# Attention, MoE and routing kernel: router columns moved into the rows of w_out, the opening and the border reordered

**Profiler page.** How to read it: one execution, slowest core, us unless ns; L and a number is a source line. 1 busy time by engine, 2 the same in 40 slices (tenths; PEclk the granted TensorE clock), 3 DMA queues, 4 the chain that set the end, 5 groups by cost and what they waited for, 6 DMA issues and landing times.

```text
span 1026.8 us, 20085 instructions
## 1 busy us (share of the span) xinstructions
PE 979.1 (95%) x5694; PEld 787.4 (77%) x5695; DVE 515.2 (50%) x1227; ACT 441.6 (43%) x805; POOL 302.7 (29%) x653
## 2 busy tenths in 40 slices
PE   5779999999999999999989999999999999999995
PEld 2557777777787777887868788888888888888884
DVE  2658665766766756777754722243252523422221
ACT  3536466655655555655652422242252423322221
POOL 2754222222232212355562212212122211222111
PEclk9879999999999999999999999999999999999998
DMA  9402232211233211521104831134151421111110
GB/s 340 164 11 83 83 93 94 85 64 61 92 103 93 84 42 43 192 56 53 31 32 128 310 107 41 41 96 159 41 204 43 162 92 41 41 41 45 47 41 31
DMA packets 64761, 92.63 MB, mean 90 GB/s; under 512 B 42945, under 2 KB 45121, under 8 KB 64705
## 3 DMA queue, kind: packets, MB, share of 16 engines
q1 hardware_dynamic: 55584, 61.96, 18.8%
q0 software_dynamic: 9120, 29.97, 8.6%
HBM read 70.37 MB, written 21.54 MB: 90 GB/s over the span
## 4 chain that ended last, share of the span: by engine, by line
PE 89%; POOL 3%; issue 2%; DVE 2%; ACT 2%; DMA 1%; SPq 0%; POOLq 0%; ACTq 0%; DVEq 0%
PE ps L1448 20%; PE ps L1542 19%; PE ps L1621 19%; PE ps L1455 8%; PE ps L1513 7%; PE ps L1522 3%; PE ps L1484 3%; PE ps L1563 2%; PE ps L1423 2%; PE ps L1441 2%; PE ps L1403 2%; POOL w_scaled L466 1%; PE ps L1412 1%; POOL w_sum L468 1%; DMA qb<-y_sorted 1%
## 5 line engine op out<-in xcount | busy, mean ns | idle before, releaser
L1542 PE MATMUL ps<-w_out,zr 128*128 128x512 f32 x864 | 226.1, 406 | 2.5 <-ACT w_out L654 2.5
L1448 PE MATMUL ps<-W,xr 128*128 (+1 forms) x912 | 219.4, 396 | 4.3 <-POOL small L604 2.8
L1621 PE MATMUL ps<-W,zr 128*128 (+1 forms) x912 | 217.2, 394 | 0.7 <-ACT zr L877 0.4
L1448 PEld LDWEIGHTS ps<-W,xr 128*128 128x128 f32 x912 | 169.5, 189 | 39.0 <-DVE xr L1202 2.8
L1621 PEld LDWEIGHTS ps<-W,zr 128*128 128x128 f32 x912 | 168.4, 188 | 34.9 <-DVE yb L1219 0.7
L1542 PEld LDWEIGHTS ps<-w_out,zr 128*128 128x128 f32 x864 | 153.1, 188 | 40.1 <-issue 6.9
L1202 DVE TENSOR_TENSOR xr<-ps,xr 128x512 fp32r<-128x512 f32 x39 | 27.0, 691 | 166.8 <-ACT xr L866 166.7
L871 ACT ACTIVATE hbuf<-ps 128x1024 f32<-128x1024 f32 x38 | 39.0, 1027 | 166.2 <-PE ps L1448 159.2
L480 POOL TENSOR_TENSOR small<-half 128x1 f32<-128x1 f32 x78 | 17.3, 221 | 315.4 <-DVE yb L1219 190.2
L877 ACT ACTIVATE zr<-ps 128x512 fp32r<-128x512 f32 x76 | 41.3, 595 | 155.2 <-PE ps L1455 155.2
L1219 DVE TENSOR_SCALAR yb<-ps,gate 128x512 f32<-128x512 f32 x38 | 28.5, 751 | 114.6 <-PE ps L1621 113.9
(11 more groups left out here) (224 smaller groups left out, 1411.9 us busy)
## 6 DMA issues: line engine op xcount, KB each, us to landing
raw_e<-w_exp SPq DMA_DIRECT2D x48, 512.0 KB, 5.5
qb<-y_sorted POOLq DMA_DIRECT2D x40, 257.0 KB, 3.0
vb<-v_t SPq DMA_DIRECT2D x16, 640.0 KB, 5.3
kb<-k_t SPq DMA_DIRECT2D x16, 576.0 KB, 4.3
qb<-q_t SPq DMA_DIRECT2D x144, 64.0 KB, 2.8
y_sorted<-pad SPq DMA_DIRECT2D x8, 257.0 KB, 3.5
raw_in<-w_moe SPq DMA_DIRECT2D x4, 512.0 KB, 9.8
raw_out<-w_moe SPq DMA_DIRECT2D x4, 512.0 KB, 8.3
```

The costliest lines, as they stand in the source:

```text
L1448: mm = nc.tensor.matmul(dst, lhs[:, a, k * P:(k + 1) * P], rhs(b, cols), start=(first and n == 0), stop=(last and n == 2))
L1542: mm = nc.tensor.matmul(y_ps, zr[:, a, k * P:(k + 1) * P], w_out[:, b, k * D:(k + 1) * D], start=(n == 0), stop=(n == 3 * KF - 1))
L1621: mm = nc.tensor.matmul(y_ps, zr[:, a, k * P:(k + 1) * P], of(b, KD * F + k * D), start=(n == 0), stop=(n == 3 * KF - 1))
```

**Timings so far.**

| what | value |
|---|---|
| time, median of 3 runs | 1030.32 us |
| the profiled execution | 1028.5 us, its span 1026.8 us |
| granted clock of TensorE, mean | 0.986 |
| busy share of PE, DVE, ACT, POOL | 95%, 50%, 43%, 29% |
| idle of PE, 0 to 100 us of the span | 29.0 us |
| idle of PE, 100 to 900 us | 5.9 us |
| idle of PE, 900 to 1027 us | 12.9 us |
| matmuls of the down product (L1542) | 864, 226.1 us |
| matmuls of the logits (L1563), transpositions of the logits (L1569) | 576, 23.2 us; 36, 9.7 us |

**Computes.**

```
p_packed = softmax(p k^T / 8) v                 # batch 8, heads 8, 576 rows, head size 64, 32 packed rows
x  = softmax(q p_packed^T / 8) p_packed         # as 4608 tokens x 512
h  = x @ w_in                                   # 512 -> 1024
s  = h * softmax(h)
ln = (s - mean(s)) / sqrt(var(s) + 1e-6) * g_ln
y  = ln @ w_out                                 # 1024 -> 512
logits = y @ w_gate                             # 8 experts
e, gate = argmax(logits), softmax(logits)[e]
out[token] = gate * relu(y @ w1[e]) @ w2[e]     # 8 experts, 512 -> 1024 -> 512
```

**Change tried.** The logits were a product of their own: 16 matmul records of `wog` with a third copy of z (`zraw`), a copy, and a transposition per tile. Now `wog` is split in high and low parts and stored as 8 more columns in each block of w_out. As 520 columns don't fit in a bank, each down matmul becomes two, 264 and 256 columns, into banks 4 and 5, with the same stationary operand. `zraw` goes; z's low part is taken from PSUM. Tile 0 gets its logits from a product of its own over 8 columns (24 matmuls). In the loop the order of PE, ACT and DVE changes with the banks: M's banks are 2 and 3, scores are in bank 6, and the choice of expert of a tile comes one turn later.

In the opening, units are taken in pairs (`k_scores(0)`, `k_scores(1)` first); the mean of w_out's rows was 15 GpSimd operations and one matmul, and is now 8 float32 matmuls of 512 columns; the gate weights go through one bank in two halves; the first down product runs as two halves of 256 columns. At the border the 8 stores of padding rows are split over two queues, and the tables that give each tile's rows come before those that give its expert; the expert loop takes `e_relu` and `e_x_hi`/`e_x_lo` one step ahead.

```diff
+HD = D // 2
+WH = HD + E
+WO = 2 * WH
...
-        w_out = sb("w_out", [P, 2, KF * D], F32R, at=w_at + 2 * half)
+        w_out = sb("w_out", [P, 2, KF, 2, WH], F32R, at=w_at + 2 * half)
...
+        y_halves = ps[:, 4:6, 0:HD]
+        lg_ps = ps[:, 4, HD:WH]
...
-            for e in range(E):
+            for e in range(0, E, 2):
...
-            def sum_rows(k):
-                if k == 0:
-                    nc.gpsimd.tensor_scalar(w_sum[:], raw_out[:, 0, :], gln[:, 0:1], None, ALU.mult).then_inc(rows_summed, 1)
-                else:
-                    nc.gpsimd.tensor_scalar(w_scaled[:], raw_out[:, k, :], gln[:, k:k + 1], None, ALU.mult).then_inc(rows_scaled, 1)
-                    nc.gpsimd.tensor_tensor(w_sum[:], w_sum[:], w_scaled[:], ALU.add).then_inc(rows_summed, 1)
+            def gains():
+                po.wait_ge(small_weights_in, 32)
+                nc.gpsimd.tensor_scalar(g_mean[:], gln[:].unsqueeze(2).broadcast_to([P, KF, P]), 1.0 / F, None,
+                                        ALU.mult).then_inc(gains_set, 1)
...
-            def out_mean():
-                pe.wait_ge(rows_summed, KF)
-                nc.tensor.matmul(ps[:, 4, :], ones_f[:], w_sum[:], start=True, stop=True).then_inc(mean_done, 1)
+            def out_mean(n):
+                pe.wait_ge(out_raw_in[n], 16)
+                for k in (2 * n, 2 * n + 1):
+                    mm = nc.tensor.matmul(y_ps, g_mean[:, k, :], raw_out[:, k, :], start=(k == 0), stop=(k == KF - 1))
...
-            def z_raw(t):
-                nc.scalar.activation(zraw[:].rearrange("p (a b) -> p a b", a=2), t_ps, ACT.Copy).then_inc(z_raw_done, 1)
-            def copy_lt(t):
-                nc.scalar.activation(lt[:], l_ps[:, LT0:LT0 + P], ACT.Copy).then_inc(logits_copied, 1)
...
-                nc.vector.tensor_tensor(zr[:, 1, :], zraw[:], zr[:, 0, :].bitcast(F32), ALU.subtract).then_inc(z_lo_done, 1)
+                nc.vector.tensor_tensor(zr[:, 1, :].rearrange("p (a b) -> p a b", a=2), t_ps,
+                                        zr[:, 0, :].bitcast(F32).rearrange("p (a b) -> p a b", a=2),
+                                        ALU.subtract).then_inc(z_lo_done, 1)
...
-            def y_down(t, first, last):
+            def y_down(t, first, last, h=None):
...
-                    mm = nc.tensor.matmul(y_ps, zr[:, a, k * P:(k + 1) * P], w_out[:, b, k * D:(k + 1) * D],
-                                          start=(n == 0), stop=(n == 3 * KF - 1))
+                    for c in range(2) if h is None else (h,):
+                        cols = WH if c == 0 and t > 0 else HD
+                        mm = nc.tensor.matmul(ps[:, 4 + c, 0:cols], zr[:, a, k * P:(k + 1) * P],
+                                              w_out[:, b, k, c, 0:cols], start=(n == 0), stop=(n == 3 * KF - 1))
...
-            def logits_t(t):
-                for k in range(KF):
-                    g = 32 * (k % 4)
-                    mm = nc.tensor.matmul(l_ps[g:g + 32, LT0:LT0 + P], wog[:, k, :], zraw[:, k * P:(k + 1) * P],
-                                          start=(k < 4), stop=(k >= 4))
-            def turn_logits(t):
-                nc.tensor.transpose(l_ps[:, LG0:LG0 + P], lt[:], ident[:]).then_inc(logits_turned, 1)
...
+            for t in range(2, NT):
                 u, v = unit_at(t), m_at(t)
-
-                late = v is not None and (t + 1) % TPP == 0
+                late = keys_late(t)
                 if there(t + 1) and not late:
                     scores(t + 1)
...
+                y_down(t - 1, 0, 4)
                 if there(t - 2):
                     rank(t - 2)
-                up_hi(t)
-                if late:
-                    scores(t + 1)
-                up_lo(t)
-                if u is not None:
-                    k_scores(u, t)
                 if v is not None:
-                    m_half(v, 0)
-                if there(t - 1):
-                    logits_t(t - 1)
-                    y_down(t - 1, 0, 8)
-                    turn_logits(t - 1)
-                    y_down(t - 1, 8, 16)
-                if v is not None:
-                    m_half(v, 1)
+                    m_both(v, t)
+                y_down(t - 1, 4, 12)
                 if u is not None:
                     k_turn(u)
-                if there(t - 1):
-                    y_down(t - 1, 16, 20)
+                y_down(t - 1, 12, 18)
                 if there(t + 1):
                     turn_a(t + 1)
...
+                y_down(t - 1, 18, 24)
+                if u is not None:
+                    k_pack(u, t)
+                turn_z(t)
```

More of the change, by code:

```diff
@@ L163, in moe_kernel @@
         hbuf = sb("hbuf", [P, F], F32)
-        zraw = sb("zraw", [P, F], F32)
         zr_at = offset[0]
         zr = sb("zr", [P, 2, F], F32R)
-        w_sum = sb("w_sum", [P, D], F32, at=hbuf_at)
-        w_scaled = sb("w_scaled", [P, D], F32, at=hbuf_at + D * 4)
-        wg_t = sb("wg_t", [P, F], F32, at=hbuf_at + F * 4)
+        g_mean = sb("g_mean", [P, KF, P], F32, at=zr_at)
         aTm_at = offset[0]
@@ L309, in m_at, with keys_late @@
             return unit_at(t - 1)
+        def keys_late(t):
+            return m_at(t) is not None and (t + 1) % TPP == 0
         def k_bank(u):
-            return 2 * (u % 2) if u < HP else 5
+            return 2 * (u % 2) if u < HP else 2
         def m_bank(u):
-            return (6, 4, 0, 2)[u] if u < HP else 6
+            return (4, 6, 0, 2)[u] if u < HP else 2
         def flat(bank, a, b):
@@ L339, in m_rows, with w_out_rows, raw_rows @@
             return M[i % 2][s * 64:(s + 1) * 64, part, 2 * batch_in(c, s) + c // 2, cols]
+        def w_out_rows(part, n):
+            return w_out[:, part, 2 * n:2 * n + 2, :, 0:HD]
+        def raw_rows(n):
+            return raw_out[:, 2 * n:2 * n + 2, :].rearrange("p k (h c) -> p k h c", h=2)
         @block.sync
@@ L375, in _ @@
                              ).then_inc(out_raw_in[n], 16)
+            load_q(0)
             load_q(1)
@@ L570, in lead_x @@
                 load_x(lead_row + t * P)
+            gains()
             for n in range(4):
                 in_lo(n)
-            for k in range(3):
-                sum_rows(k)
             probs(0)
-            for k in range(3, KF):
-                sum_rows(k)
             probs(1)
-            out_lo(0)
-            out_lo(1)
+            for n in range(4):
+                out_lo(n)
+            probs(2)
             factor(0)
-            out_lo(2)
-            probs(2)
-            out_lo(3)
             po.wait_ge(numbers_cast, 10)
@@ L782, in first_hi, with e_x_hi @@
                 nc.scalar.activation(W[:, 0, 0, k * CH:(k + 1) * CH], raw_e[:, k, :], ACT.Copy).then_inc(first_hi_done, 1)
+            def e_x_hi(t):
+                act.wait_ge(e_x_turned, t + 1)
+                wait(act, e_hidden, t)
+                nc.scalar.activation(xr[:, 0, :], x_ps, ACT.Copy).then_inc(e_x_hi_done, 1)
             k_exp(0)
+            in_hi(0)
             k_et(0)
-            in_hi(0)
             k_exp(1)
+            in_hi(1)
+            k_et(1)
             k_pt(0)
-            k_et(1)
-            in_hi(1)
-            first_m_hi(0)
             k_exp(2)
             k_pt(1)
+            in_hi(2)
             k_et(2)
-            in_hi(2)
+            first_m_hi(0)
+            k_exp(3)
+            in_hi(3)
+            k_et(3)
+            k_pt(2)
             first_m_hi(1)
[L797 to L800, removed]
+            k_pt(3)
             first_m_hi(2)
-            k_pt(3)
             exp_s(0)
             first_m_hi(3)
+            a_hi(0)
             out_t(0)
+            exp_s(1)
             out_t(2)
-            a_hi(0)
+            out_hi(0)
+            exp_h(0)
+            out_hi(1)
             out_t(4)
+            a_hi(1)
+            squares(0)
+            z_hi(0)
+            out_hi(2)
             out_t(6)
[L810 to L816, removed]
+            out_hi(3)
             exp_s(2)
[L818 to L821, removed]
+            gates(0)
+            gates(1)
             exp_h(1)
-            out_hi(3)
+            gate_hi()
             k_exp(HP)
+            squares(1)
+            a_hi(2)
             k_et(HP)
-            a_hi(2)
-            squares(1)
-            exp_l(0)
             copy_y(0)
@@ L899, in e_step @@
                     e_split_hi(o, other, range(NCH // 2, NCH))
-            e_x_hi(0)
+                e_relu(t + 1)
+                e_x_hi(t + 2)
             z_hi(NT - 1)
-            z_raw(NT - 1)
-            copy_lt(NT - 1)
+            exp_l(NT - 2)
+            act.wait_ge(squares_summed, NT)
             e_relu(0)
             e_x_hi(1)
-            exp_l(NT - 1)
             copy_y(NT - 1)
             e_h_hi(0)
+            exp_l(NT - 1)
+            act.wait_ge(counts_kept, 1)
+            act.wait_ge(padding_set, 3)
+            for e in range(1, E, 2):
+                c = act.value_load(cnt_i[0:1, e:e + 1], min_val=0, max_val=N)
```

(169 more changed lines are left out.)

407 lines of the change are left out of this document (201 added, 206 removed).

**Outcome.** Faster: a run takes 2.3% less time than it did.

The kernel after takes 1006.97 us (median of 4 runs, 1005.26 to 1008.05) against 1030.17 us before; the ratio is 0.9774, interval 0.9757 to 0.9791. Measured again later, the same kernel took 1011.73 us against 1029.53 us (0.9830, 0.9811 to 0.9849). The two intervals don't meet, so the gain is 18 to 23 us. A time from one chip is therefore not held against a time from another where 5 us matter; there the trace decides.

The account below looks back on a forecast made before the run. The prediction took TensorE's own instruction list to bound the loop. Its terms, loop 6, opening 8, border and end 1, summed to 15 us less, rounded down to 13 for new waits: 1017 us, range 1004 to 1033.

Parts of the forecast that it names:

- the loop: Loop over tiles: 24 us of work removed, 18 us of further matmul and load pairs added, about 6 us gained.
- the opening: Before the loop: GpSimd's w_scaled and w_sum hold 20 us of the chain; 8 us expected back.
- the rest: Border and end of the kernel: put at 0 to 2 us, counted as 1 us less in the sum.
- the price of a further matmul: Loop, down product: 0.018 us per further instruction plus 0.003 us for 8 columns; 24 per tile cost 0.51 us.
- The fixed cost at which the loop would gain nothing: Loop: at 0.027 us for each further instruction, the added matmuls would cancel the gain.
- The way to the other side: Loop: second half's weight load isn't hidden, 26 us more, time near 1047 us; chance of slower 0.15.
- The logits' own price: Loop, TensorE: logits 0.57 us and transposition 0.11 us removed per tile, 0.68 us, some 24 us over 35 tiles.

**Why the prediction was right, and for what wrong reasons.**

The forecast was 1017 us, 13 less, from three terms, the loop 6, the opening 8 and the rest 1, rounded down. The kernel took 1006.97 us (1011.73 on a second chip), 18 to 23 us less. By one profiled execution of each the terms were 15.5, 3.6 and 4.4 us. The direction and the place were right: TensorE's list bounds the loop, and the loop gained most. The range held the time in part by luck, since the opening was overrated by 4.4 us and the part behind the loop underrated by 3.4, and the two nearly cancel. The loop's term was too small by 9.5 us.

**The main cause is the loop's list of TensorE.** TensorE was busy for 149.5 of 150 us there before, and from 100 to 500 us it waited 0.5 us in all, 1.7 after; so no waits went away, work did. The change takes the logits (0.57 to 0.65 us) and their transposition (0.11 us) off each tile and adds 24 matmuls with weight loads that cost 0.14 us together in a tile without unit work: 11.32 us per such tile before, 10.67 after. Each side was measured alone. With only the down product cut in two halves, the kernel before took 5.7 us more in the loop (1036.94 against 1029.98 us in all, of which some 4 us fell in the opening of the profiled execution). With only the logits' work put back on TensorE, the kernel after took 24.2 us more in the loop, and 1034.11 us in all, above the 1030 of before. What was taken out adds up to 23.6 us by its pieces in the trace before. 23.6 - 5.7 = 17.9 us; 3.5 us of that were lost again in the one place told next, which leaves 14.4, and 15.5 are seen. The last 1 us is open.

**Some 3 us were lost again in one place.** The loads of the first expert's weights, 4 MB, now land so shortly before the queries of tile 29 are needed that TensorE waits for these: 14.19 us from tile 27 to 28, where it had been 11.25 and would be 10.7 with the mean gain of a tile. With the queries issued first this was 12.23 us (14.02 in the unchanged kernel on the same chip), the loop was 2.4 us shorter, and the kernel took 1009.31 and not 1011.73 us, a difference whose intervals overlap a little. That the loads came closer because the choice of expert is one turn later and the tiles are shorter is read from the order and wasn't tested.

**The term that was mis-sized is the price of a further matmul.** The forecast took 512 columns at one per cycle of 2.4 GHz, 0.213 us, from a pitch of 0.231 (the time from one matmul to the next) and called the rest, 0.018 us, a fixed cost of each instruction, so that the second halves cost 0.51 us per tile. They cost 0.14 us, and 0.19 with the halves alone in the kernel before. (The fixed cost at which the loop would gain nothing is 0.025 us by the forecast's own numbers, and not the 0.027 that it gives.) The rest isn't a fixed cost: 512 columns took 0.239 us and 264 or 256 columns 0.122 us, nearly in proportion, so that a further instruction costs 0.006 to 0.008 us. What the rest is stays open. The pair of load and matmul has a floor: the product for tile 0's logits alone has 8 columns per matmul and still takes 2.77 us for 24, at the full clock (1.00 from 79 to 82 us).

```profile
79.06 2.77 PE ps L1612 x24
```

That is 0.115 us each, only 0.007 less than the 0.122 us of 256 columns. In float32 the scores' records of 64 columns took 0.105 us each (8 in 0.84 us) and the transpositions of 128 columns 0.109 us (8 in 0.87 us), near the same floor. This reads as a weight load that 256 columns are just long enough to hide; a float32r width between 8 and 256 columns wasn't run, so the cause of the floor is argued and not shown. The Trainium skill, "TensorE: Matmul & The Clock Gate", in its section on LDWEIGHTS, gives the time of a load in ns as its columns over 1.2; for 128 columns that is an estimate of 107 ns, and the trace's 105 to 115 ns per narrow pair are near it. Its section on the back-to-back issue gap says that the spacing of matmuls is set by load and matmul together, which this trace bears out; the 131 ns that it gives for 512 columns is not seen here, where they take 0.239 us.

**The way to the other side didn't come.** The forecast's strongest rival, a weight load that shows, priced the second load by a transposition of 128 columns, 0.109 us, less its columns, and came to 26 us more in the loop. But the 0.109 us read as the floor of a pair, which a wide matmul already fills, and not as a load that adds to every matmul. With the halves alone the kernel before paid 5.7 us in the loop; at that price all 864 second halves would have cost 48 us.

**The logits' own price was right.** The forecast took 0.68 us per tile, 24 us in all; the pieces in the trace add up to 23.6 us, and put back the work cost 24.2.

**The opening gained 3.6 us (2.4 on the second chip) and not 8.** The forecast read the chain of waits: 18% of the first 110 us on GpSimd's sums of w_out's rows. A chain names what came last, not how far behind the next one is. With only the sums replaced by matmuls the kernel before took 1030.50 us against 1029.98, no gain, and reached tile 2 2.3 us later. VectorE's low parts of M and copies of w_out held TensorE up to 51 us, and the new matmuls took 7.08 us after the others, so that the mean was ready at 64.1 us, before at 61.5. In the kernel after these matmuls stand between the units, from 28 to 41 us; TensorE is idle for 0.9 us between 20 and 40 us there and was for 4.5 before. What each further step of the new opening gives was not measured alone.

**Behind the loop the change gained 4.4 us in one execution, 2.3 on the second chip, and not 1.** Before, TensorE waited 2.8 us for the low parts of the first expert's weights and ran on at 0.67 of its clock (535 to 540 us). The wait stands on the page before; the forecast gave the border 0 to 2 us from no row and named no wait. With only the split of these weights put back one tile later, the kernel after had a wait of 3.2 us again and a clock of 0.66. Up to the third expert tile that cost 5.0 us; to the end it was 4.2 to 6.3 us more than the kernel after, but only 2.3 us more than another kernel with the new border on the same chip. Two kernels with the new border in which only the loop was edited took 499.1 and 498.4 us behind it, where the kernel before took 499.5. So this gain is between 0.4 and 4.4 us in single executions. The four executions with the new border (the kernel after twice, and these two) reached the third expert tile 4.5 to 5.1 us sooner than before, counted from the end of the loop, and lost 0.7 to 4.1 us of it again up to the fifth: TensorE now comes to the fourth expert tile before its rows, and waited for them 1.8 us in the kernel after, 2.9 on the second chip and 3.7 to 3.8 in those two. The new order of the padding stores and of the tables was not tried alone.

**What to carry to other kernels.**

On an engine that never idles, price a rearrangement by instructions of the size that it will have, not by taking the ideal time off a longer one: here the pitch of 512 columns told nothing true of the fixed cost, and narrow records of the same trace, 64 columns at 0.105 us, would have pointed to a floor. A matmul could be cut in two at almost no cost, most likely because each half (256 columns, 0.122 us) stayed above the floor of load and matmul together (0.115 us); look for that floor before cutting finer. Taking away the work that a chain of waits names gives only the distance to the next chain. And when TensorE comes sooner, transfers that were just in time may be late: here it got a new wait in two places, for the queries of tile 29 and for the rows of the fourth expert tile.

**What the runs showed of the hardware that was not expected.**

- In float32r, 256 to 264 columns took 0.122 us and 512 columns 0.239 us per matmul in the same place of the loop; 8 columns took 0.115 us in the opening.
- Right behind the 24 matmuls of 8 columns the granted clock was 0.75 from 80 to 85 us, although TensorE was busy all through (5.00 of 5 us); from 79 to 82 us it was 1.00.
- The 16 float32 records of the logits before, with 32 stationary columns and 128 moving ones, took 0.57 us, 0.036 each, far below that floor; they went to four groups of 32 output partitions in turn. A transposition cost 0.11 us between matmuls of the down product and 0.26 us right behind such records.
- A wait of TensorE of under 3 us could be followed by a lower granted clock: 0.67 behind the 2.8 us before, 0.73 behind the 1.7 us for the queries after, in 5 us windows. The second cost about as much again as the wait: scores and up product took 1.10 + 2.87 + 1.52 us and not 0.84 + 1.91 + 0.92. It wasn't so each time: behind the wait of 1.8 us that ended at 550.95 us in the same execution the clock was 1.00 in every 5 us window up to 585 us.
- The kernel after differed by 4.8 us between its two measurements (1006.97 and 1011.73 us), while the kernel before differed by 0.6 us (1030.17 and 1029.53 us). The parts that differed in the profiles were the opening (1.2 us, with a clock of 0.93 and not 1.00 from 60 to 80 us) and the first expert tiles (2.2 us), not the loop (0.2 us).
